# A fused attention and two-layer MoE kernel: three reorderings in its second layer

## The chip, the cores and the metric

The kernel runs on one core of one Trainium2 chip. The metric is the device time of one execution in microseconds; three runs gave a median of 1092.02 (1091.9 to 1092.95). TensorE (PE) multiplies, ScalarE (ACT) and VectorE (DVE) work element by element, SyncE (SP) issues nearly all DMAs. Matmuls read SBUF and write one of eight PSUM banks of 2 KB per partition.

## The reference

With 6016 tokens and 256 channels:

```
qn, kn = q / norm(q over tokens), k / norm(k over tokens)
a = softmax(kn^T qn / tau);  x = v @ a                       # 256 x 256 attention over channels
h = x @ w_in (256 x 2048);   g = h if h>=1, 0 if h<=-1, else (h+1)^2/4;   x = g @ w_out
xn = x / rms(x) * rms_g
out = (silu(xn @ w_gate) * (xn @ w_val)) @ w_out2            # 256 x 1536, then 1536 x 256
```

Everything is float32.

## The kernel before

Tokens are taken in six blocks T = 0 to 5: five of 1024 tokens (two halves of 512) and the last of 896 (two halves of 448). Each layer runs over all blocks in turn. Layer 2 runs from about 547 us to the end of the span. In a block it goes over six pairs j = 0 to 5 of 128-wide slices of the hidden dimension; r = 6 T + j numbers the 36 pairs.

**Products.** A 256 x 256 by 256 x 1024 multiplication is done by Strassen's scheme in Winograd's form: seven products p1, p2, p7, p6, p4, p5, p3 (this order) instead of eight. In layer 2 each pair has two such sets, m = 0 for the gate (`cg`) and m = 1 for the value (`cv`). Every factor is held as a high and a low part (`_hi`, `_lo`), and a product is three matmuls (L1289 to L1291). p1, p6, p5 and p3 write one bank (0 for m = 0, 1 for m = 1), p2 bank 2, p7 and p4 bank 3. As p6 overwrites the sum of p1, ScalarE first copies p1 out (`spare` to `s1`), and likewise p7 to `s7` before p4 and p6 to `s2` before p5. VectorE adds: `combine11` (needs p2 and `s1`, gives `c11_ready`), `combine21` (p4 and `s2`), `combine22` (p5 and `s7`, gives `c22_ready`). p3 waits for `c22_ready`.

**From pair to output.** ScalarE applies Silu to `cg` in three instructions (L710, L718, L722), VectorE multiplies with `cv` (`multiply11`, `multiply2` twice, `multiply12`), then for each quarter (f, h) of the pair ScalarE makes the high part (`h_high`, L541) and VectorE the low part (`h_low`). TensorE multiplies these with `wo2` into banks 4 to 7, one pair behind, in pieces set between the products of the next pair: `piece_wide` (matmuls L1330 to L1332) for blocks 0 to 4 and `piece2` (L1351 to L1355, 256 columns) for the last block, where a piece is (f, c), c a chunk of 128 tokens. Chunks 0 to 3 (NCH = 4) are in banks 4 and 5, chunks 4 to 6 in banks 6 and 7. A piece of chunk 0, 3 or 4 waits for a low part: the first or second `h_lo` for chunk 0, the third for f = 1 and the fourth for f = 0 else.

When the last pair of a block is through, `copy_out(T, 0)` and `copy_out(T, 1)` on ScalarE bring banks 4-5 and 6-7 to SBUF, VectorE transposes them (pairs 2, 3, 3 and 5 of the next block) and SyncE stores them. In the last block there is no transpose; each half is stored behind its copy.

**Order.** Each engine has one instruction stream, written out by hand; an instruction waits at its place on semaphores and holds all behind it. At a block's head (`onto`: j = 0 and T > 0) ScalarE also has parts of the new input (`xc_high`), and in the last pair of a block (`into`) the quarter (1, 0) is left for the next head. Block 0 also prepares the weights of later pairs: VectorE's `wc_low(j, 0)` and `wc_low(j, 1)` are the low parts of 1024 and 768 columns of the weights of pair j.

Of the kernel before, what the change touches and what calls it, by code (L numbers as in the profile page):

```python
# [26 lines left out]
def build(nc, q, k, v, tau, w_in, w_out, w_gate, w_val, w_out2, rms_g, out):  # L27
# [10 lines left out]
    WT = -(-N // WIDE)  # L38
    WLAST = N - (WT - 1) * WIDE
    NCH = BANK // P  # L40
    N1 = PAIRS1 * WT
    N2 = PAIRS2 * WT
# [14 lines left out]
    def chunks(T):  # L57

        return 2 * half(T) // P
# [20 lines left out]
    def pieces_of(T):  # L80

        early = [(f, c) for f in (0, 1) for c in range(min(NCH, half(T) // P))]
        early += [(f, c) for c in range(half(T) // P, NCH) for f in (0, 1)]
        return early + [(f, c) for f in (1, 0) for c in range(NCH, chunks(T))]

    EARLY = 2 * NCH
    CELLS = [(0, 0), (1, 0), (1, 1), (0, 1)]
# [2 lines left out]
    with ExitStack() as ctx:  # L90
# [344 lines left out]
        def _(act):  # L435
# [164 lines left out]
            for n1 in range(N1):  # L600
                T, p = divmod(n1, PAIRS1)
# [79 lines left out]
            for r in range(N2):  # L681
                T, j = divmod(r, PAIRS2)
                n, G, X = half(T), N1 + 2 * r, WT + T
                into, onto = j == PAIRS2 - 1 and T + 1 < WT, j == 0 and T > 0
                if onto:
                    xc_high(X, "p5")
                    xc_high(X, "p3")
                    h_high(r - 1, 1, 0)
                elif r:
                    h_high(r - 1, 1, 1)  # L690
                else:
                    relu(N1 - 1, 3)
                spare(s1, "p1", c11_ready, G, n, 0, s1_ready)
                if onto:
                    h_high(r - 1, 1, 1)
                elif r:
                    h_high(r - 1, 0, 1)
                else:
                    square(N1 - 1, 1)
                spare(s7, "p7", c22_ready, G, n, 3, s7_ready)  # L700
                spare(s2, "p6", c21_ready, G, n, 0, s2_ready)
                if onto:
                    h_high(r - 1, 0, 1)
                if r == 0:
                    xc_high(X, "p3")
                    g_high(N1 - 1, 1)
                if r == 1:
                    copy_y(WT - 1, 1)
                act.wait_ge(c11_ready, G + 1)
                nc.scalar.activation(cg[:, 0, 0:n], cg[:, 0, 0:n], ACT.Silu).then_inc(silu11_ready, 1)  # L710
                if T in (1, 2):
                    if j in (0, 3):
                        y_squares(SUMS1 + 2 * T - 2 + j // 3)
                if r in (1, 3):
                    wo2_high((r + 1) // 2)
                act.wait_ge(c21_ready, G + 1)
                act.wait_ge(c22_ready, G + 1)
                nc.scalar.activation(cg[:, 1, 0:2 * n], cg[:, 1, 0:2 * n], ACT.Silu).then_inc(silu2_ready, 1)  # L718
                act.wait_ge(made["p3"], G + 1)
                if r:  # L720
                    act.wait_ge(h_lo_ready, 4 * r)
                nc.scalar.activation(cg[:, 0, n:2 * n], ps[:, 0, 0:n], ACT.Silu).then_inc(silu12_ready, 1)  # L722
                G += 1
                spare(s1, "p1", c11_ready, G, n, 1, s1_ready)
                if onto:
                    copy_out(T - 1, 0)
                if r == 0:
                    copy_y(WT - 1, 0)
                if into:
                    xc_high(X + 1, "p1")  # L730
                    xc_high(X + 1, "p2")
                spare(s7, "p7", c22_ready, G, n, 3, s7_ready)
                spare(s2, "p6", c21_ready, G, n, 1, s2_ready)
                if into:
                    xc_high(X + 1, "p7")
                    xc_high(X + 1, "p6")
                    xc_high(X + 1, "p4")
                h_high(r, 0, 0)
                if r < 4:
                    wc_high(r + 2, 0)  # L740
                    wc_high(r + 2, 1)
                if T in (2, 3) and j == 0:
                    root_mean_square(T - 1)
                if not into:
                    h_high(r, 1, 0)
                if onto:
                    copy_out(T - 1, 1)
            r = N2 - 1
            h_high(r, 1, 1)
            h_high(r, 0, 1)  # L750
# [4 lines left out]
        def _(dve):  # L755
# [136 lines left out]
            def wc_low(j, part):  # L892
                dve.wait_ge(wc_hi_ready[j], part + 1)
                s = slice(0, 4) if part == 0 else slice(4, 7)
                nc.vector.tensor_tensor(wc_lo[j][:, s], wc_raw[j][:, s], wc_hi[j][:, s].bitcast(F32),
                                        ALU.subtract).then_inc(wc_split[j], 1)
# [225 lines left out]
            for r in range(N2):  # L1122
# [5 lines left out]
                if onto:  # L1128
                    xc_low(X, "p6")
                    multiply2(r - 1, 0)  # L1130
                    multiply2(r - 1, 1)
                    xc_low(X, "p4")
                    h_low(r - 1, 0, 0)
                    multiply12(r - 1)
                    h_low(r - 1, 1, 0)
                    xc_low(X, "p5")
                    h_low(r - 1, 1, 1)
                    xc_low(X, "p3")
                    dve.wait_ge(h_lo_ready, 4 * r - 1)
                    combine11(cg, r, 0)  # L1140
                    combine22(cg, r, 0)
                    combine21(cg, r, 0)
                    h_low(r - 1, 0, 1)
                elif r:
                    multiply2(r - 1, 1)
                    h_low(r - 1, 1, 0)
                    multiply12(r - 1)
                    h_low(r - 1, 1, 1)
                    dve.wait_ge(h_lo_ready, 4 * r - 2)
                    combine11(cg, r, 0)  # L1150
                    h_low(r - 1, 0, 1)
                    if r <= 4:
                        wc_low(r + 1, 0)
                    if T in (1, 2) and j in (1, 4):
                        y_squares_sum(half_sum)
                    if T in (1, 2) and j in (2, 5):
                        sum_channels(half_sum)
                    if T and j == 3:
                        transpose_out(T - 1, 1)
                    combine21(cg, r, 0)  # L1160
                    if r <= 4:
                        wc_low(r + 1, 1)
                    if T and j in (2, 3, 5):
                        transpose_out(T - 1, {2: 0, 3: 2, 5: 3}[j])
                    if T in (1, 2) and j in (1, 4):
                        transpose_sums(half_sum)
                    dve.wait_ge(h_lo_ready, 4 * r - 1)
                    combine22(cg, r, 0)
                else:
                    xc_low(X, "p4")  # L1170
                    xc_low(X, "p5")
                    combine11(cg, r, 0)
                    maximum(N1 - 1, 1)
                    combine21(cg, r, 0)
                    xc_low(X, "p3")
                    combine22(cg, r, 0)
                    g_low(N1 - 1, 1)
# [54 lines left out]
        def _(pe):  # L1232
# [102 lines left out]

            def piece2(r, i):
                T, j = divmod(r, PAIRS2)
                order = pieces_of(T)
                f, c = order[i]
                late = c >= NCH  # L1340
                if c in (0, NCH) or c * P < half(T) < (c + 1) * P:
                    whole = c == 0
                    pe.wait_ge(h_lo_ready, 4 * r + ((2 if f else 1) if whole else (3 if f else 4)))
                if i == (EARLY if late else 0) and j == 0:
                    pe.wait_ge(o_copied, 2 * T - (0 if late else 1))
                dst = ps[:, 4 + c // 2, (c % 2) * C:(c % 2 + 1) * C]
                tok = slice(c * P, (c + 1) * P)
                first = (1 if late else 0) == f
                start, stop = j == 0 and first and c % 2 == 0, j == PAIRS2 - 1 and not first
                u = 2 * j + f  # L1350
                nc.tensor.matmul(dst, h_hi[:, f, tok], wo2_hi[:, u, :], start=start, stop=False,  # L1351
                                 skip_group_check=True)
                nc.tensor.matmul(dst, h_hi[:, f, tok], wo2_lo[:, u, :], start=False, stop=False,  # L1353
                                 skip_group_check=True)
                last = nc.tensor.matmul(dst, h_lo[:, f, tok], wo2_hi[:, u, :], start=False, stop=stop,  # L1355
                                        skip_group_check=True)
                if i in (EARLY - 1, len(order) - 1):
                    last.then_inc(h_used, 1)

            pe.wait_ge(ones_ready, 1)  # L1360
# [141 lines left out]
```

## Time and profile before

| what | value |
|---|---|
| median of three runs | 1092.02 us |
| profiled execution, its own time | 1092.36 us |
| its span (first to last instruction) | 1090.6 us |
| PE busy | 1081.7 us, 99% |
| DVE busy | 869.9 us, 80% |
| ACT busy | 799.9 us, 73% |
| low part `h_lo` on DVE, mean of 144 | 677 ns |
| granted TensorE clock, mean | 1.000 |

Busy time says how long an engine had an instruction under way. Matmuls are pipelined: each lasts longer than the step to the next one, so a short stand-still doesn't show as idle PE but as a larger step between two starts. The queue of weight loads (PEld) shows it as idle time.

### The profile page before, as it was taken

The page shows a single profiled execution, that of the slowest core. Times are in us where ns is not written, and L with a number is a line of the kernel's source. Part 1 is how long each engine was busy: PE and PEld are TensorE (multiplying, and loading weights), DVE is VectorE, ACT ScalarE, POOL GpSimd, SP SyncE. Part 2 cuts the span into 40 slices and gives each one's busy share as a digit, 9 for nine tenths or more (in the row PEclk, how much of TensorE's full clock was granted, in tenths as well). Part 3 has the DMA queues.
Part 4 walks back from the last instruction along what each step waited for, and adds up shares of the span by engine and source line. Part 5 has one row for each costly group of instructions (what it writes and reads, how often), then busy time and mean ns, then how long its engine had stood idle before and what let it go on. Part 6 is the DMA issues. An engine that isn't in the chain of part 4 may idle for free.

```text
span 1090.6 us, 14324 instructions
## 1 busy us (share of the span) xinstructions
PE 1081.7 (99%) x4948; PEld 906.4 (83%) x4948; DVE 869.9 (80%) x1273; ACT 799.9 (73%) x1150; POOL 2.3 (0%) x13
## 2 busy tenths in 40 slices
PE   8999999999999999999999999999999999999998
PEld 7888888888888888888888888888888888888998
DVE  6798987887887887889999887787877878777665
ACT  5598898898898898898986665667567557556554
POOL 0000000000000000000000000000000000000000
PEclk9999999999999999999999999999999999999999
DMA  9812012012012010012231010120111102011012
GB/s 355 301 30 36 4 39 40 0 40 39 1 39 34 1 39 1 1 61 75 58 107 44 1 39 20 20 51 25 37 20 39 18 3 54 1 20 20 1 20 54
DMA packets 109594, 48.77 MB, mean 45 GB/s; under 512 B 85330, under 2 KB 99282, under 8 KB 109522
## 3 DMA queue, kind: packets, MB, share of 16 engines
q1 hardware_dynamic: 108802, 46.81, 15.6%
q10 hardware_dynamic: 720, 1.05, 0.3%
q8 instruction: 39, 0.64, 0.2%
q14 instruction: 33, 0.27, 0.1%
HBM read 35.52 MB, written 12.32 MB: 44 GB/s over the span
## 4 chain that ended last, share of the span: by engine, by line
PE 97%; DVE 2%; DMA 1%; issue 0%; ACT 0%; ACTq 0%; DVEq 0%
PE ps L1289 17%; PE ps L1291 17%; PE ps L1290 17%; PE ps L1309 8%; PE ps L1310 8%; PE ps L1311 8%; PE ps L1330 5%; PE ps L1332 5%; PE ps L1331 5%; PE ps L1363 4%; PE ps L1245 1%; PE ps L1351 1%; PE ps L1353 1%; PE ps L1355 1%; DMA qk_sb<-in_k_dram 1%
## 5 line engine op out<-in xcount | busy, mean ns | idle before, releaser
L437 ACT ACTIVATE s<-ps 128x512 f32<-128x512 f32 (+1 forms) x360 | 210.5, 588 | 34.5 <-PE ps L1291 20.5
L1289 PE MATMUL ps<-xc_hi,wc_hi 128*128 128x512 f32 (+1 forms) x504 | 196.1, 389 | 0.1
L1291 PE MATMUL ps<-xc_hi,wc_lo 128*128 128x512 f32 (+1 forms) x504 | 194.4, 386 | 0.0
L1290 PE MATMUL ps<-xc_lo,wc_hi 128*128 128x512 f32 (+1 forms) x504 | 194.3, 386 | 0.0
L1309 PE MATMUL ps<-g_hi,wo_hi 128*128 128x512 f32 (+1 forms) x384 | 150.1, 391 | 0.2 <-DVE g_lo L830 0.2
L437 ACT ACTIVATE h_hi<-cg 128x512 fp32r<-128x512 f32 (+1 forms) x144 | 88.3, 619 | 83.8 <-DVE cg L928 80.6
L1311 PE MATMUL ps<-g_hi,wo_lo 128*128 128x512 f32 (+1 forms) x384 | 148.1, 386 | 0.0
L1310 PE MATMUL ps<-g_lo,wo_hi 128*128 128x512 f32 (+1 forms) x384 | 148.1, 386 | 0.0
L814 DVE TENSOR_TENSOR h_sb<-ps,s 128x512 f32<-128x512 f32 (+1 forms) x144 | 97.8, 679 | 58.7 <-PE ps L1291 57.8
L830 DVE TENSOR_TENSOR g_lo<-h_sb,g_hi 128x1024 fp32r<-128x1024 f32 (+1 forms) x96 | 114.9, 1197 | 9.3 <-ACT g_hi L437 8.4
L908 DVE TENSOR_TENSOR h_lo<-cg,h_hi 128x512 fp32r<-128x512 f32 (+1 forms) x144 | 97.5, 677 | 30.3 <-ACT h_hi L437 26.5
L814 DVE TENSOR_TENSOR cv<-ps,s 128x512 f32<-128x512 f32 (+1 forms) x108 | 73.2, 678 | 58.5 <-PE ps L1291 52.3
L437 ACT ACTIVATE g_hi<-h_sb 128x1024 fp32r<-128x1024 f32 (+1 forms) x96 | 99.9, 1040 | 22.9 <-DVE h_sb L821 12.4
L1289 PE MATMUL ps<-xc_hi,w1c_hi 128*128 128x512 f32 (+1 forms) x288 | 112.3, 390 | 0.2
L1289 PEld LDWEIGHTS ps<-xc_hi,wc_hi 128*128 128x128 f32 x504 | 94.7, 188 | 21.3 <-ACT s L437 1.8
L1290 PE MATMUL ps<-xc_lo,w1c_hi 128*128 128x512 f32 (+1 forms) x288 | 111.2, 386 | 0.0
L1291 PE MATMUL ps<-xc_hi,w1c_lo 128*128 128x512 f32 (+1 forms) x288 | 111.2, 386 | 0.0
L1291 PEld LDWEIGHTS ps<-xc_hi,wc_lo 128*128 128x128 f32 x504 | 94.7, 188 | 17.8
L1290 PEld LDWEIGHTS ps<-xc_lo,wc_hi 128*128 128x128 f32 x504 | 94.8, 188 | 16.7
L495 ACT ACTIVATE q_sb<-q_sb 128x1024 f32<-128x1024 f32 (+1 forms) x96 | 99.7, 1039 | 1.5
L490 ACT ACTIVATE q_sb<-h_sb 128x1024 f32<-128x1024 f32 (+1 forms) x96 | 79.8, 831 | 20.8 <-DVE h_sb L814 20.5
L814 DVE TENSOR_TENSOR cg<-ps,s 128x512 f32<-128x512 f32 (+1 forms) x108 | 72.8, 678 | 27.5 <-PE ps L1291 25.6
(130 smaller groups left out, 1855.1 us busy)
## 6 DMA issues: line engine op xcount, KB each, us to landing
y_scratch<-y_sb SPq DMA_DIRECT2D x10, 512.0 KB, 3.0
xraw<-y_scratch SPq DMA_DIRECT2D x10, 512.0 KB, 4.3
out_dram<-outT_sb SPq DMA_DIRECT2D x80, 64.0 KB, 1.9
vstage<-in_v_dram SPq DMA_DIRECT2D x64, 64.0 KB, 2.4
qk_sb<-in_q_dram SPq DMA_DIRECT2D x7, 512.0 KB, 11.8
qk_sb<-in_k_dram SPq DMA_DIRECT2D x7, 512.0 KB, 13.4
wo_raw<-in_moe_w_out_dram SPq DMA_DIRECT2D x7, 512.0 KB, 10.2
w_in_raw<-in_moe_w_in_dram SPq DMA_DIRECT2D x4, 512.0 KB, 9.6
```

What stands on the lines that cost most here:

```text
L437: return nc.scalar.activation(dst, src, ACT.Copy, **kw)
L490: nc.scalar.activation(dst, src, ACT.Relu, bias=0.5, scale=0.5).then_inc(relu_ready, 1)
L495: nc.scalar.activation(q_sb[:, rows, 0:n], q_sb[:, rows, 0:n], ACT.Square).then_inc(square_ready, 1)
L814: nc.vector.tensor_tensor(dst, ps[:, bank, 0:n], spare[:, 0:n], ALU.add).then_inc(ready, 1)
L830: nc.vector.tensor_tensor(g_lo[:, rows, 0:n], h_sb[n1 % 2][:, rows, 0:n], g_hi[:, rows, 0:n].bitcast(F32), ALU.subtract).then_inc(g_lo_rea ...
L908: nc.vector.tensor_tensor(h_lo[:, f, cell], cg[:, f, cell], h_hi[:, f, cell].bitcast(F32), ALU.subtract).then_inc(h_lo_ready, 1)
L1289: nc.tensor.matmul(dst, w_h, x_h, start=p in ("p1", "p2", "p7"), stop=False, skip_group_check=True)
L1290: nc.tensor.matmul(dst, w_h, x_l, start=False, stop=False, skip_group_check=True)
L1291: nc.tensor.matmul(dst, w_l, x_h, start=False, stop=True, skip_group_check=True).then_inc(made[p], 1)
L1309: nc.tensor.matmul(dst, wo1_hi[:, u, cols], g_hi[:, qt, 0:n], start=start, stop=False)
L1310: nc.tensor.matmul(dst, wo1_hi[:, u, cols], g_lo[:, qt, 0:n], start=False, stop=False)
L1311: last = nc.tensor.matmul(dst, wo1_lo[:, u, cols], g_hi[:, qt, 0:n], start=False, stop=stop)
```

## The change

Four edits in layer 2. On ScalarE the second half of a finished block's output is copied in pair 1 of the next block, behind the first Silu, instead of at the end of pair 0. At a block's head the high part of quarter (1, 0) of the last pair comes behind `spare(s1)` instead of ahead of it. On VectorE, in pairs 1 to 4 of block 0, `wc_low(r + 1, 1)` comes behind `combine22` instead of ahead of it. And TensorE takes the pieces of the very last pair in another order; the semaphore that lets the first half be copied moves with piece (1, 3).

```diff
+    def final_order():
+
+        order = [(f, c) for f in (0, 1) for c in range(NCH - 1)]
+        order += [(1, NCH), (1, NCH + 1), (0, NCH - 1), (1, NCH - 1)]
+        return order + [piece for piece in pieces_of(WT - 1) if piece not in order]
...
                 if onto:
                     xc_high(X, "p5")
                     xc_high(X, "p3")
-                    h_high(r - 1, 1, 0)
...
                 spare(s1, "p1", c11_ready, G, n, 0, s1_ready)
                 if onto:
+                    h_high(r - 1, 1, 0)
                     h_high(r - 1, 1, 1)
...
                 nc.scalar.activation(cg[:, 0, 0:n], cg[:, 0, 0:n], ACT.Silu).then_inc(silu11_ready, 1)
+                if T and j == 1:
+                    copy_out(T - 1, 1)
...
                 if not into:
                     h_high(r, 1, 0)
-                if onto:
-                    copy_out(T - 1, 1)
...
                     combine21(cg, r, 0)
-                    if r <= 4:
-                        wc_low(r + 1, 1)
...
                     combine22(cg, r, 0)
+                    if r <= 4:
+                        wc_low(r + 1, 1)
...
             def piece2(r, i):
                 T, j = divmod(r, PAIRS2)
-                order = pieces_of(T)
+                order = final_order() if r == N2 - 1 else pieces_of(T)
...
-                if i in (EARLY - 1, len(order) - 1):
+                if i in (order.index((1, NCH - 1)), len(order) - 1):
                     last.then_inc(h_used, 1)
```

The order of the last pair was (0,0) (0,1) (0,2) (1,0) (1,1) (1,2) (0,3) (1,3) (1,4) (1,5) (1,6) (0,4) (0,5) (0,6). It becomes (0,0) (0,1) (0,2) (1,0) (1,1) (1,2) (1,4) (1,5) (0,3) (1,3) (1,6) (0,4) (0,5) (0,6). For the other pairs of the last block the semaphore's place is unchanged.

## Rows read from the trace of the kernel before

**Rows 1.** The page's chain that ended last, by engine.

```profile
PE 97%; DVE 2%; DMA 1%; issue 0%; ACT 0%; ACTq 0%; DVEq 0%
```

**Rows 2.** Waits of the weight loads, 545 to 1091 us: total us, times, longest.

```profile
PEld ps L1289 <- ACT s L437: 1.8, 5, 0.4
PEld ps L1289 <- issue: 1.2, 5, 0.3
PEld ps L1289 <- DVE cg L814: 0.9, 3, 0.4
PEld ps L1289 <- DVE cv L814: 0.8, 2, 0.5
...
```

**Rows 3.** Timeline of PE, head of pair 1, block 2: start, duration.

```profile
745.04 0.39 PE L1291 MATMUL ps<-xc_hi,wc_lo 128*128 128x512 f32 x1
...
747.57 0.39 PE L1330 MATMUL ps<-h_hi,wo_hi 128*128 128x512 f32 x1
```

**Rows 4.** Timeline of PE, head of block 2, pair 0.

```profile
728.59 0.39 PE L1291 MATMUL ps<-xc_hi,wc_lo 128*128 128x512 f32 x1
...
729.95 0.39 PE L1291 MATMUL ps<-xc_hi,wc_lo 128*128 128x512 f32 x1
...
731.64 0.40 PE L1289 MATMUL ps<-xc_hi,wc_hi 128*128 128x512 f32 x1
```

**Rows 5.** Timeline of ACT at rows 3; in brackets idle before, releaser.

```profile
742.78 0.63 ACT L437 ACTIVATE h_hi<-cg 128x512 fp32r<-128x512 f32 x1 [1.43 <-DVE cg L928]
743.32 1.01 ACT L437 ACTIVATE outT_sb<-ps 128x1024 f32<-128x1024 f32 x1
744.22 0.62 ACT L437 ACTIVATE h_hi<-cg 128x512 fp32r<-128x512 f32 x1
744.74 0.59 ACT L437 ACTIVATE s<-ps 128x512 f32<-128x512 f32 x1
```

**Rows 6.** Timeline of ACT, pair 1 of block 3: the second Silu.

```profile
840.39 1.06 ACT L718 ACTIVATE cg<-cg 128x1024 f32<-128x1024 f32 x1 [1.09 <-DVE cg L814]
```

**Rows 7.** Timeline of ACT at rows 4.

```profile
728.93 0.62 ACT L437 ACTIVATE h_hi<-cg 128x512 fp32r<-128x512 f32 x1
729.45 0.58 ACT L437 ACTIVATE s<-ps 128x512 f32<-128x512 f32 x1
729.93 0.62 ACT L437 ACTIVATE h_hi<-cg 128x512 fp32r<-128x512 f32 x1
730.45 1.30 ACT L437 ACTIVATE s<-ps 128x512 f32<-128x512 f32 x2
```

**Rows 8.** Timeline of PEld, pair 4 of block 0: the load of p3.

```profile
614.29 0.19 PEld L1289 LDWEIGHTS ps<-xc_hi,wc_hi 128*128 128x128 f32 x1 [0.37 <-DVE cg L814]
```

**Rows 9.** Timeline of DVE at rows 8.

```profile
612.69 0.95 DVE L895 TENSOR_TENSOR wc_lo<-wc_raw,wc_hi 128x768 fp32r<-128x768 f32 x1
613.55 0.69 DVE L814 TENSOR_TENSOR cg<-ps,s 128x512 f32<-128x512 f32 x1
```

**Rows 10.** Waits of the whole span, those before combinations into `cv`.

```profile
DVE cv L814 <- PE ps L1291: 52.3, 65, 2.7
```

**Rows 11.** Timeline of PE among the last pieces, 256 columns each.

```profile
1083.13 0.28 PE L1355 MATMUL ps<-wo_hi,h_lo 128*128 128x256 f32 x1
...
1083.96 0.28 PE L1355 MATMUL ps<-wo_hi,h_lo 128*128 128x256 f32 x1
```

**Rows 12.** Timeline of ACT at the end: the two output copies.

```profile
1084.64 1.02 ACT L437 ACTIVATE out_sb<-ps 128x1024 f32<-128x1024 f32 x1 [1.73 <-PE ps L1355]
1086.79 0.81 ACT L437 ACTIVATE out_sb<-ps 128x768 f32<-128x768 f32 x1 [1.13 <-PE ps L1355]
```

**Rows 13.** Busy by stretch; the last two columns are DMA share and GB/s.

```profile
1086.60:1088.30 1.70, 0.15 (x2) 0.00 (x0) 0.00 (x0) 0.81 (x1) 0.00 (x0) 1.00 0.92 308
1088.50:1089.80 1.30, 0.00 (x0) 0.00 (x0) 0.00 (x0) 0.00 (x0) 0.00 (x0) 0.98 0.89 303
```

## The prediction

> **What bounds the kernel.** I read the chain of waits first: 97% of the span ends on TensorE [rows 1], and its granted clock stands at full speed in every slice of the page. So a microsecond is won only where TensorE itself stands still, or behind its last matmul. The list of waits of its weight-load queue names those places [rows 2]. For layer 2 the reader should see four short lines, 4.7 us in all. Five waits are for a spare copy on ScalarE (1.8 us), five are put down to "issue" (1.2), three are for a combination into `cg` (0.9), two for one into `cv` (0.8). The change can win from these rows, from one stall among the last matmuls and from the store at the end, hardly from anything else.
>
> What such a wait costs TensorE follows from its matmul starts. Undisturbed, 512-column matmuls start every 0.227 us (six starts from 728.59 to 729.95 [rows 4]). From 745.04 to 747.57 are ten [rows 3], so 2.27 was due and 2.53 went by: 0.26 lost, at one of the "ACT s" waits, which have 0.36 idle each. From 729.95 to 731.64 are seven [rows 4], 1.59 due and 1.69 taken: 0.10 lost, at an "issue" wait of 0.24 each. So 0.10 to 0.14 of an entry is cover (the load normally runs one matmul ahead) and the rest is lost. I use idle minus 0.12.
>
> **Part 1, the second half of the finished output is copied a pair later.** The five "ACT s" waits are product p6 at the head of pair 1 in blocks 1 to 5: p6 overwrites the bank of p1, so it needs `s1`. ScalarE's order there is `h_high` 742.78, `outT_sb` copy 743.32, `h_high` 744.22, `s1` 744.74 to 745.33 [rows 5], so that p6's load, wanted with the start of the matmul ahead at 745.04, gets it some 0.3 late. p1's last matmul started at 743.68 (six starts before 745.04 [rows 3]), so `s1` could have begun near 744.11 and the copy (0.90 to the next start) is what makes it late. Without it `h_high` starts near 743.4, `s1` ends near 744.70, and the load wants it at 745.04: 0.3 to spare. All five waits go: 1.8 - 5 x 0.12 = 1.2 by the list, 5 x 0.26 = 1.3 by the example. I take 1.25.
>
> The copy itself (1.01 us, five of them) lands behind the first Silu of pair 1, before the Silu of 1024 elements. In that place ScalarE is idle for 1.09 us in the block where it is busiest (a table load stands in front of it) [rows 6]. So it costs nothing; if that cover were gone, the second Silu would be 1 us late, and what waits for it are `silu12` and then product p1 of the next pair, more than 6 us on. The copy's own waits (pieces of the last pair done, earlier stores landed) are met long before. Its followers: the pieces that reuse its banks come in the second half of pair 1, some 4 us after it; the transposes on VectorE come in pairs 3 and 5, and SyncE's stores behind them. None is near. Bounds: 0 (something else holds `s1` at the same moment) to 1.4 gained.
>
> **Part 2, at a block's head `h_high(r-1,1,0)` behind `s1`.** The five "issue" waits are p6 again, in pair 0. ScalarE runs `h_high` 728.93, `s1` 729.45, `h_high` 729.93, `s7` 730.45 [rows 7]. p1's last matmul starts 728.59 and takes 0.39 [rows 4]; with 0.04 for the semaphore `s1` can begin at 729.02 and end at 729.60, 0.43 earlier than now. p6's load wanted it at 729.95 and got it at 730.03 plus the semaphore. The waits go: 1.2 - 5 x 0.12 = 0.6.
> But what goes behind pays: `s1` at 729.02, then the two `h_high` at 729.50 and 730.02 (starts 0.48 and 0.52 apart, as now), then `s7` at 730.54, 0.09 later than before, ready at 731.13 and seen at 731.17. p4's matmul starts at 731.64, its load is wanted one matmul earlier, 731.41, and 0.1 earlier still since p6 no longer waits: 731.31. 0.14 to spare in a block of 512; in the last block the matmuls are shorter (448) and the margin is about zero. I book 0.6 less 0.05 for that: 0.55. Bounds: 0 (the wait moves wholly to p4) and 0.65. On VectorE the low part that waits for this `h_high` stands behind `multiply12`, about 0.4 after it is ready; nothing there.
>
> **Part 3, the weight's second low part behind `combine22`.** Product p3 waits for `c22`. In pair 4 VectorE does the low part 612.69 and the combination 613.55, and p3's load idles 0.37 until 614.29 [rows 8, 9]. p5's last matmul starts seven matmuls ahead of the undisturbed p3 (614.18), at 612.59; 0.39 for it and 0.1 to VectorE give 613.08 as the combination's new start, 613.77 its end, and p3's load wants it at 613.95. The wait goes: 0.37 - 0.12 = 0.25. The other two "cg" entries share 0.53 [rows 2]: one is the same pattern in pair 1, the other belongs to a later block. Pair 1 gives 0.26 - 0.12, with its rounding 0.1; pairs 2 and 3 show no wait. Together 0.35. What stands behind on VectorE comes 0.3 to 0.7 later (the gap between the combinations is now empty), and runs into idle time of VectorE before the combinations into `cv` (65 entries, 0.8 us on the mean [rows 10]), so at most some 0.3 us shows at `c11`, which TensorE wants half a pair, 7 us, later. The weight itself is needed in the next pair, 7 us on. Bounds: -0.3 (a late `cv` combination costs one wait) to 0.36.
>
> **Part 4, the last pair's blocks in another order.** Piece (0,3) waits for the last `h_lo`. Three starts from 1083.13 take 0.83 instead of 3 x 0.12 [rows 11]: 0.47 lost. Two late blocks (six matmuls, 0.72) now stand before it, and these need only the third `h_lo`. The fourth let TensorE go at 1083.6 and takes 0.68 on the page's mean, so the third was there by 1082.9, before they start at 1083.25. The whole 0.47 goes, on TensorE. How much of it reaches the end is another matter. The first half's signal is now six matmuls later and 0.47 earlier: 1084.64 becomes 1084.89, so its store starts 0.25 later; the second copy goes from 1086.79 to 1086.33 (ScalarE is free at 1085.91), its store 0.46 earlier [rows 12]. The DMA engines are 0.92 busy from 1086.60 to 1088.30 with the first store and 0.89 from 1088.50 to 1089.80 with the second [rows 13]. The first stream now runs 1086.85 to 1088.55, the second is ready at 1088.05 and finds the engines taken. Joined they take 1.7 x 0.92 + 1.3 x 0.89 = 2.72 us if perfectly packed, 3.0 if not: end between 1089.57 and 1089.85, against 1089.80. Gain between -0.05 and 0.23; I take 0.15. Upper bound if the streams don't hinder each other: 0.46.
> The Trainium skill bears on this ("DMA: Bandwidth & Descriptors"). Its section "Anatomy of one DMA" gives a fixed cost plus bytes over a rate for each transfer; taken for each alone, the whole 0.46 would arrive and the sum would be 0.3 larger. Its section "Queues, rings and completion order" has the descriptors of one issuing engine consumed in ring order, so that the second store stands behind the first; by that rule 0.15 holds. The trace before has the two streams apart, so no row decides it.
>
> **Sum.** 1.25 + 0.55 + 0.35 + 0.15 = 2.3 us. The profiled execution took 1092.36 us (span 1090.6), 0.34 above the median of the runs shown. With the change that is 1090.06, and the median 1092.02 becomes 1089.7. 2.3 us are 0.21%, right at the 0.2% (2.2 us, below 1089.84) that a measurement of this kernel can tell from no change.
>
> **Rivals.**
> A, the tail gives all: the streams overlap freely, 0.46 for 0.15: 1089.4. For it: the second store is smaller (384 against 512 KB). Against: 0.9 busy engines. Chance 0.12.
> B, part 2 swaps `s1` for `s7`: TensorE waits at p4 as long as it did at p6. For it: margins of 0.14 and less. Against: a slip of 0.09 only. Gain 1.75: 1090.3. Chance 0.18.
> C, part 1 doesn't do what it says: `h_high(r,1,1)` and `s1` are held by VectorE's `multiply2` rather than by the copy, and the five waits stay. Against: 742.78 to 744.22 has no idle entry on ScalarE. Gain 1.05: 1091.0. Chance 0.1.
> D, slower: at the five block heads the delayed `h_high(r-1,1,0)` (728.93 to 729.50, 0.57 late) holds VectorE's queue: its low part, two low parts of the input, then `combine11` and `combine22`, on which p3 waits. Price 0.57 a head, 1.14 if ScalarE and VectorE then wait on each other in turn; it decides from 0.46 a head (2.3 / 5). 5 x 0.57 - 2.3 = 0.5 slower, 1092.6, up to 5 x 1.14 - 2.3 = 3.4 slower, 1095.4. Against: VectorE's low part has 0.4 of slack. Chance 0.05.
> The forecast has the remaining 0.55, its own range 1089.3 to 1090.2.
>
> **Numbers.** The range holds A, the forecast and B, and reaches toward C: 1089.1 to 1090.9. Faster by over 0.2%: two thirds of the forecast (0.37), nearly all of A (0.11), a little of B: 0.51. Slower: over 0.2% only the upper part of D: 0.03. The rest, 0.46, within.
>
> **What would show it.** Weight-load waits in layer 2 without the five "ACT s" and the five "issue" entries, one "cg" wait left of three, `cv` unchanged (0.8), and no gap behind 1083.1. A wait of p4 behind `s7` near 731.3 or in the last block means B. At the end two DMA stretches without a gap. The forecast is wrong if the entries go and the span doesn't follow by about 2.1 us.

## The result, and the profile after

| | before | after |
|---|---|---|
| median of 13 runs each | 1092.25 us (1090.58 to 1092.95) | 1089.62 us (1088.52 to 1091.7) |
| profiled execution, span | 1090.6 us | 1087.9 us |
| PE, DVE, ACT busy | 1081.7, 869.9, 799.9 us | 1080.0, 869.1, 802.7 us |

The ratio is 0.9977 with a 95% interval of 0.9969 to 0.9984: 2.5 us faster, between 1.7 and 3.4. 2.3 us and 1089.7 were forecast.

The weight-load waits of the kernel after in layer 2 (us in total, times, longest; the lines of the kernel are six higher than before) answer to [rows 2]:

```profile
PEld ps L1295 <- DVE cv L820: 0.7, 2, 0.4
PEld ps L1295 <- DVE cg L820: 0.3, 1, 0.3
```

The five "ACT s", the five "issue" and two of the three "cg" entries are gone, and nothing has come in their place. What was 4.7 us is 1.0.

ScalarE at the head of block 2, pair 0, in the kernel after, then at the head of pair 1, then where the copy now stands (start, duration; in brackets the idle time ahead):

```profile
727.97 0.60 ACT L443 ACTIVATE s<-ps 128x512 f32<-128x512 f32 x1
728.47 1.14 ACT L443 ACTIVATE h_hi<-cg 128x512 fp32r<-128x512 f32 x2
729.51 1.10 ACT L443 ACTIVATE s<-ps 128x512 f32<-128x512 f32 x2
...
741.60 1.23 ACT L443 ACTIVATE h_hi<-cg 128x512 fp32r<-128x512 f32 x2 [1.43 <-DVE cg L934]
742.93 0.60 ACT L443 ACTIVATE s<-ps 128x512 f32<-128x512 f32 x1
...
746.88 0.63 ACT L716 ACTIVATE cg<-cg 128x512 f32<-128x512 f32 x1
747.42 1.01 ACT L443 ACTIVATE outT_sb<-ps 128x1024 f32<-128x1024 f32 x1
748.58 1.06 ACT L726 ACTIVATE cg<-cg 128x1024 f32<-128x1024 f32 x1
```

Against [rows 5] the two high parts now run into each other and `s1` follows. Between the Silus the copy takes what was idle [rows 6], and the second Silu starts 0.15 behind it. TensorE beside it:

```profile
727.54 0.39 PE L1297 MATMUL ps<-xc_hi,wc_lo 128*128 128x512 f32 x1
...
728.90 0.39 PE L1297 MATMUL ps<-xc_hi,wc_lo 128*128 128x512 f32 x1
...
730.49 0.39 PE L1295 MATMUL ps<-xc_hi,wc_hi 128*128 128x512 f32 x1
...
743.86 0.39 PE L1297 MATMUL ps<-xc_hi,wc_lo 128*128 128x512 f32 x1
...
746.13 0.39 PE L1336 MATMUL ps<-h_hi,wo_hi 128*128 128x512 f32 x1
```

The first three answer to [rows 4]: the seven steps behind the second take 1.59 us, not 1.69. The last two answer to [rows 3]: ten steps in 2.27, not 2.53. Neither stretch has a late start left.

VectorE in pair 4 of block 0 (against [rows 9]): the combination stands first, 0.35 idle ahead of it, and the low part behind:

```profile
612.71 0.69 DVE L820 TENSOR_TENSOR cg<-ps,s 128x512 f32<-128x512 f32 x1 [0.35 <-PE ps L1297]
613.32 0.95 DVE L901 TENSOR_TENSOR wc_lo<-wc_raw,wc_hi 128x768 fp32r<-128x768 f32 x1
```

And the end, ScalarE's two copies and the stretches with DMA share and GB/s in the last two columns, against [rows 12, 13]:

```profile
1082.34 1.02 ACT L443 ACTIVATE out_sb<-ps 128x1024 f32<-128x1024 f32 x1 [2.00 <-PE ps L1361]
1083.78 0.81 ACT L443 ACTIVATE out_sb<-ps 128x768 f32<-128x768 f32 x1 [0.41 <-PE ps L1361]
```

```profile
1084.30:1085.90 1.60, 0.00 (x0) 0.00 (x0) 0.00 (x0) 0.29 (x1) 0.00 (x0) 1.00 1.01 335
1085.90:1087.20 1.30, 0.00 (x0) 0.00 (x0) 0.00 (x0) 0.00 (x0) 0.00 (x0) 1.00 0.83 294
```

The copies start 1.44 us apart instead of 2.15, and the two streams touch. The joined stream begins 0.84 us behind the last matmul's start (1083.46) and lasts 2.90 us. The forecast had that start at 1086.01 (1086.47 less 0.46) and the stream's at 1086.85, also 0.84 behind, and its end 2.7 to 3.0 later.

Since the runs of one kernel scatter by more than a part is worth, I also compare the starts of the same matmuls in each profile. Three stretches: A, from one at the beginning of layer 2 (547.05 in the kernel before) to one in pair 2 of the last block (1028.74); B, from there to 1076.15; C, from there to the last matmul's start; and the tail, from that start to the start of the span's last record. What came before layer 2 scatters from profile to profile in code that is the same (by 0.7 us, in four_stores by 2 us), and is left out. The last column is worked out from the rounded ones and good to 0.02.

| profile | A | B | C | tail | sum against before |
|---|---|---|---|---|---|
| before | 481.69 | 47.41 | 10.33 | 4.05 | |
| after | 479.41 | 47.41 | 9.86 | 4.37 | -2.43 |
| p1_only | 480.35 | 47.41 | 10.33 | 4.05 | -1.34 |
| p2_only | 481.01 | 47.41 | 10.33 | 4.04 | -0.69 |
| p3_only | 481.33 | 47.41 | 10.31 | 4.04 | -0.39 |
| p4_only | 481.74 | 47.79 | 9.88 | 4.38 | +0.31 |
| p4_again | 481.73 | 47.79 | 9.88 | 4.38 | +0.30 |
| copy_first | 481.51 | 47.79 | 9.88 | 4.39 | +0.09 |
| copy_first_again | 481.49 | 47.41 | 9.86 | 4.37 | -0.35 |
| no_first_store | 479.48 | 47.41 | 9.86 | 4.03 | -2.70 |
| act_store | 479.37 | 47.41 | 9.86 | 4.37 | -2.47 |
| best | 479.35 | 47.41 | 9.86 | 3.16 | -3.70 |
| four_stores | 479.35 | 47.41 | 9.86 | 3.15 | -3.71 |
| best2 | 479.03 | 47.41 | 9.86 | 3.15 | -4.03 |

### The profile page after: what moved, and what is told of

Same layout as the page of the kernel before. It is cut to its first block, busy times and chain, and to the rows that moved or that the text cites. A ratio compares the mean times of both kernels' runs of the same rounds, so it can differ in the third digit from the quotient of the medians.

```text
span 1087.9 us, 14324 instructions
## 1 busy us (share of the span) xinstructions
PE 1080.0 (99%) x4948; PEld 907.4 (83%) x4948; DVE 869.1 (80%) x1273; ACT 802.7 (74%) x1150; POOL 2.3 (0%) x13
## 4 chain that ended last, share of the span: by engine, by line
PE 97%; DVE 1%; DMA 1%; issue 0%; ACT 0%; ACTq 0%; DVEq 0%
PE ps L1295 17%; PE ps L1296 17%; PE ps L1297 17%; PE ps L1315 8%; PE ps L1316 8%; PE ps L1317 8%; PE ps L1338 5%; PE ps L1336 5%; PE ps L1337 5%; PE ps L1369 4%; PE ps L1251 1%; PE ps L1361 1%; PE ps L1357 1%; PE ps L1359 1%; DMA qk_sb<-in_k_dram 1%
```

## The experiments

### One part at a time

The first four runs are the kernel before with one part of the diff each (their diffs are that part, as printed ahead of the prediction).

> The kernel before with part 1 alone (second output half copied in pair 1, behind the first Silu). Theory (the copy in front of s1 held p6 at the head of pair 1, and fits into ScalarE's idle time in its new place): the five 'ACT s' entries of the weight loads (1.8 us) are gone, all other entries of layer 2 stay, the step from the first matmul of layer 2 to the last is 1.25 us shorter (1.2 to 1.4), the time 1.25 us under the kernel before. Rival C (multiply2 on VectorE held s1): the entries stay at 1.8 us and the time does not move. Rival E (the gain needs part 2 with it, since both move ScalarE's work at a block's head): under 0.8 us.

Measured: 1091.05 us, ratio 0.9986 (0.9977 to 0.9996). The waits, as [rows 2] has them:

```profile
PEld ps L1289 <- issue: 1.2, 5, 0.3
PEld ps L1289 <- DVE cg L814: 0.9, 3, 0.4
PEld ps L1289 <- DVE cv L814: 0.7, 2, 0.5
PEld ps L1351 <- DVE h_lo L908: 0.4, 1, 0.4
```

The "ACT s" entries are gone, the others stay, and A is 1.34 shorter. C (rival) and E are out.

> The kernel before with part 2 alone (at a block's head the high part of quarter (1,0) behind s1). Theory: the five 'issue' entries (1.2 us) are gone and the matmul stream of layer 2 is 0.6 us shorter (0.5 to 0.7); the 'ACT s' entries stay at 1.8. Rival B (the wait moves from s1 at p6 to s7 at p4): five new entries near 1 us and 0 to 0.2 us won.

Measured: 1091.93 us, ratio 0.9993 (0.9984 to 1.0002), which by itself doesn't tell it from the kernel before. In the profile:

```profile
PEld ps L1289 <- ACT s L437: 1.8, 5, 0.4
PEld ps L1289 <- DVE cg L814: 0.9, 3, 0.4
PEld ps L1289 <- DVE cv L814: 0.7, 2, 0.4
```

No "issue" entry, none new, A 0.68 shorter. Rival B is out, in the last block too.

> The kernel before with part 3 alone (the weight's second low part behind combine22 in pairs 1 to 4). Theory: two of the three 'DVE cg' entries are gone, 0.9 us becomes 0.3, and the matmul stream is 0.35 us shorter. Rival (what stands behind on VectorE is late instead): the 'DVE cv' entries grow from 0.8 us by 0.3 or more and the stream is as long as before.

Measured: 1092.03 us, ratio 0.9995 (0.9985 to 1.0004). "DVE cg" is down to 0.3 us in 1 entry, "DVE cv" stands at 0.7 in 2, A is 0.36 shorter. What VectorE does later there shows in no wait of TensorE.

> The kernel before with part 4 alone (other order of the last pair's blocks). Theory (the second store's packets find the DMA engines busy with the first): the matmul stream is 0.47 us shorter, but the stretch from the last matmul's start to the end of the span grows from 4.10 us to 4.4, so that 0.15 us (0 to 0.25) arrives. Rival A (the stores overlap freely): that stretch stays 4.10 and 0.46 us arrives.

Measured: 1091.82 us, ratio 0.999 (0.9981 to 1.0). C is 0.45 shorter and the tail 0.33 longer, as the theory had it; 0.12 arrives. So rival A is out: the tail did not stay as it was. But B is 0.38 longer in this profile and A has 0.05 more, so that the matmul stream and tail of this profile are no shorter at all. That was not expected; it is taken up below (p4_again).

### Is a later pair needed for the copy?

The kernel after, with the copy in pair 0 again, but ahead of the high part behind which it stood before:

```diff
-                if T and j == 1:
-                    copy_out(T - 1, 1)
...
+                if onto:
+                    copy_out(T - 1, 1)
                 if not into:
                     h_high(r, 1, 0)
```

> The kernel after, with the second output half copied in pair 0 again, but ahead of h_high(r,1,0) instead of behind it; ScalarE is idle for 1.43 us in front of that h_high in the kernel before. Theory (the copy can't start before the last pieces of the old block are through, near the end of pair 0, so the idle time ahead of it is of no use; only a later place frees s1): the five 'ACT s' entries are back with about 1.8 us, 1.25 us slower than the kernel after. Rival F (it is enough to take the copy out of the way of s1 by using the idle time in pair 0, a later pair isn't needed): no 'ACT s' entries, same time as the kernel after.

Measured: 1092.36 us, ratio 1.0 (0.9991 to 1.001): all that the kernel after had won is gone, twice what the theory expected by the times, and 1.7 times by stretch A (below). ScalarE there, and its waits:

```profile
741.90 1.03 ACT L443 ACTIVATE outT_sb<-ps 128x1024 f32<-128x1024 f32 x1 [1.39 <-PE ps L1338]
742.83 1.14 ACT L443 ACTIVATE h_hi<-cg 128x512 fp32r<-128x512 f32 x2
743.87 0.59 ACT L443 ACTIVATE s<-ps 128x512 f32<-128x512 f32 x1
744.81 0.63 ACT L443 ACTIVATE h_hi<-cg 128x512 fp32r<-128x512 f32 x1 [0.35 <-DVE cg L941]
745.34 1.07 ACT L443 ACTIVATE s<-ps 128x512 f32<-128x512 f32 x2
```

```profile
PEld ps L1295 <- ACT s L443: 3.1, 10, 0.4
```

The copy waits 1.39 us for the last pieces of the old block (L1338), so the idle time ahead of it is not used: F is out. `s1` is late again, five entries. And five more: the high part of (1, 0) now comes 0.9 later, VectorE's low part behind it too, with it `multiply12` (L941), for which the next high part waits 0.35; behind that stands `s7`, and p4 waits. A is 2.1 longer than in the kernel after, against 1.25 expected: the theory had the place right and had counted five waits of ten (B, 0.38 longer in this profile, is taken up below).

### What bounds the tail?

Two versions of the kernel after. In the first the store of the first half is left out:

```diff
             for i, (a, b) in enumerate(((0, NCH), (NCH, chunks(T)))):
+                if i == 0:
+                    continue
                 sp.wait_ge(o_copied, 2 * T + i + 1)
...
-            sp.wait_ge(out_stored, STORED * (WT - 1) + 32)
+            sp.wait_ge(out_stored, STORED * (WT - 1) + 16)
```

> The kernel after without the store of the first half of the last block (512 KB are left out of the output); all else equal. Theory (the second store's packets wait for the first's): its stretch from the last matmul's start to the end goes from 4.44 us back to about 4.1 us, 0.33 us less. Rival (that stretch is the second store's own fixed time): it stays 4.44.

Measured: 1089.35 us, ratio 0.9973 (0.9962 to 0.9983); tail 4.03. (The expectation counts the tail up to the end of the span, the table up to the last record's start, some 0.05 less.) Alone, the same 384 KB land sooner; this is the profile's list of issues, first this run, then the kernel with part 4 alone, in which both stores run:

```profile
out_dram<-out_sb SPq DMA_DIRECT2D x1, 384.0 KB, 2.5
```

```profile
out_dram<-out_sb SPq DMA_DIRECT2D x1, 512.0 KB, 3.0
out_dram<-out_sb SPq DMA_DIRECT2D x1, 384.0 KB, 2.9
```

In the second version ScalarE issues the second store:

```diff
             copy_out(WT - 1, 1)
+            act.wait_ge(o_copied, 2 * WT)
+            act.dma_start(out[(WT - 1) * WIDE + NCH * P:(WT - 1) * WIDE + chunks(WT - 1) * P, :].rearrange(
+                "(b p) c -> p b c", p=P), out_sb[:, NCH:chunks(WT - 1), :]).then_inc(out_stored, 16)
```

> The kernel after with the second store of the last block issued by ScalarE instead of SyncE, so that it doesn't stand behind the first in one ring. Theory G (the DMA engines themselves are full, whichever ring): the stretch from the last matmul's start to the end stays 4.4 us (4.3 to 4.5), both stores finishing late. Rival H (order in the ring holds it): the stretch is 4.1 us.

Measured: 1089.98 us, ratio 0.998 (0.9971 to 0.9989); tail 4.37, as with one ring. Its list of issues and its stretches:

```profile
out_dram<-out_sb SPq DMA_DIRECT2D x1, 512.0 KB, 3.0
out_dram<-out_sb ACTq DMA_DIRECT2D x1, 384.0 KB, 2.9
```

```profile
1084.70:1086.20 1.50, 0.00 (x0) 0.00 (x0) 0.00 (x0) 0.32 (x1) 0.00 (x0) 1.00 0.98 326
1086.20:1087.60 1.40, 0.00 (x0) 0.00 (x0) 0.00 (x0) 0.00 (x0) 0.00 (x0) 1.00 0.88 307
```

So the order in one ring doesn't hold the second store (H is out). Both streams together move no more than some 330 GB/s, with the 16 engines 0.98 busy (G). Whether the engines themselves or the memory behind them set that rate, these runs don't separate.

### A better tail, and one wait more

If the engines are the limit, the first bytes have to leave sooner and fewer may be left for the end. In `four_stores` each bank is copied and stored by itself, and the last pair's blocks are ordered so that bank after bank is finished:

```diff
+        order = [(0, 0), (0, 1), (0, 2), (1, 0), (1, 1), (1, 2), (1, 4), (1, 5), (0, 3), (1, 3), (0, 4), (0, 5),
+                 (1, 6), (0, 6)]
...
+                if r == N2 - 1:
+                    if order[i] in ((1, 1), (1, 3), (0, 5), (0, 6)):
+                        last.then_inc(bank_done, 1)
...
-            copy_out(WT - 1, 0)
-            copy_out(WT - 1, 1)
+            for i in range(4):
+                m = min(2, chunks(WT - 1) - 2 * i) * C
+                act.wait_ge(bank_done, i + 1)
+                if i == 0:
+                    act.wait_ge(out_stored, STORED * (WT - 1))
+                copy(out_sb[:, 2 * i:2 * i + 2, :].rearrange("p n c -> p (n c)")[:, 0:m],
+                     ps[:, 4 + i, 0:m]).then_inc(bank_copied, 1)
```

(SyncE then issues four stores, one behind each copy; those lines are left out here.) `best` also has `combine22(cv)` ahead of `combine21(cv)` in pair 0 of block 0; `best2` has `h_low(0, 0, 0)` behind `combine21(cv)` there instead.

> The kernel after with two further edits. The last block is copied and stored bank by bank in four steps (banks 4, 5, 6, 7; order of the last pair's blocks so that each bank is finished in turn), and in pair 0 of block 0 combine22 into cv stands ahead of combine21. Theory: the first store's packets start some 2.3 us earlier, the last one has 128 KB instead of 384, the stretch from the last matmul's start to the end becomes 2.5 us instead of 4.44 (-1.9), and one of the two 'DVE cv' entries (0.4 us) goes (-0.25): 2.1 us faster than the kernel after, 4.6 faster than before. Rival: each store pays a fixed time in the queue one behind the other (4 x 2 us), and the stretch grows to 6 us or more; or the swap only moves the wait to product p7 of the next pair.

Measured: 1088.27 us, ratio 0.9965 (0.9952 to 0.9977). The tail is 3.16 instead of 4.37, 1.2 won where 1.9 was expected. The stretches of `best`:

```profile
1082.50:1083.40 0.90, 0.90 (x9) 0.90 (x9) 0.00 (x0) 0.60 (x1) 0.00 (x0) 1.00 0.87 291
1083.40:1084.20 0.80, 0.77 (x7) 0.56 (x5) 0.00 (x0) 0.60 (x1) 0.00 (x0) 1.00 0.00 0
1084.30:1086.30 2.00, 0.00 (x0) 0.00 (x0) 0.00 (x0) 0.29 (x1) 0.00 (x0) 1.00 0.96 327
```

The first bank leaves early, then the engines stand idle for 0.8 us, since the second bank isn't complete; the other 640 KB run in one piece and set the end. My estimate had overlooked that they stay bound by the DMA rate (327 GB/s). What the new order of blocks and what the four smaller stores each give of the 1.2 us, no run separates. The swap won nothing: the wait of p3 is gone, and two have come in the next pair, 0.47 at p6 and 0.16 at p4. Counted from the start of layer 2 and against `four_stores`, combination 21 is 0.7 later, both `multiply2`, the high parts and `s1` 0.3 later, and TensorE, which no longer waits at p3, wants `s1` some 0.3 earlier:

```profile
564.41 0.19 PEld L1307 LDWEIGHTS ps<-xc_hi,wc_hi 128*128 128x128 f32 x1 [0.47 <-ACT s L447]
```

> The kernel with four stores at the end, without the swap of combine22 and combine21 that the run 'best' also had. Theory (the swap only moved the wait from p3 to p6 of the next pair): the matmul stream of layer 2 is as long as the kernel after's (545.26 us), with two 'DVE cv' entries and no 'ACT s' entry; the stretch behind the last matmul's start is 3.16 us instead of 4.37, so 1.2 us faster than the kernel after. Rival (the swap did win, and something else in 'best' lost it): the stream is longer than 545.5.

Measured: 1088.54 us, ratio 0.9966 (0.9952 to 0.9979). A is the same as with the swap (479.35), the tail 3.15, two "cv" entries, no "ACT s" of layer 2. The theory holds.

> The kernel with four stores, and in pair 0 of block 0 the low part h_low(0,0,0) behind combine21 into cv. VectorE idles 0.70 us in front of that low part, waiting for ScalarE, while p4 is done; combine21 fits into that idle time, so combine22 comes 0.6 earlier and p3 does not wait, and multiply2 is not late either. Theory: one 'DVE cv' entry is left (0.3), no 'ACT s' entry, the stream is 0.35 us shorter than with four stores alone (544.9), 1.55 us faster than the kernel after. Rival (whatever is moved there, the wait comes back in the next pair, as in 'best'): a new entry of about 0.5 us and the stream stays 545.2.

Measured: 1087.89 us, ratio 0.9963 (0.995 to 0.9975). VectorE, first in the kernel after, then in `best2`:

```profile
559.32 0.69 DVE L914 TENSOR_TENSOR h_lo<-cg,h_hi 128x512 fp32r<-128x512 f32 x1 [0.70 <-ACT h_hi L443]
559.92 1.28 DVE L820 TENSOR_TENSOR cv<-ps,s 128x512 f32<-128x512 f32 x2
```

```profile
559.03 0.69 DVE L829 TENSOR_TENSOR cv<-ps,s 128x512 f32<-128x512 f32 x1
559.64 0.68 DVE L923 TENSOR_TENSOR h_lo<-cg,h_hi 128x512 fp32r<-128x512 f32 x1
560.34 0.69 DVE L829 TENSOR_TENSOR cv<-ps,s 128x512 f32<-128x512 f32 x1
```

The idle 0.70 is used; the low part itself comes 0.1 later, no new wait appears, and A is 0.32 shorter than in `four_stores`. This is the fastest version: by the traces 1.6 us under the kernel after, 4.0 under the one before.

### Two profiles again

> The same kernel as 'p4_only', profiled a second time. There a half pair of the last block took 6.826 us of matmul starts instead of the 6.773 of most other profiles, 0.42 us over that block, which hid the 0.46 won among the last pieces. If that is a state of the single execution, this profile most likely has 6.773 and a stream 0.46 us under the kernel before's (547.6); if it belongs to this kernel's code or data placement, it has 6.826 again.

Measured: 1092.24 us in a single run. B is 47.79 again: the expectation of 47.41 was wrong.

> The same kernel as 'copy_first', profiled a second time; its first profile had the 6.826 us too. State of the execution: 6.773 here, stream 0.42 us shorter, the ten waits unchanged (3.1 us). Property of the kernel: 6.826 again.

Measured: 1091.97 us in a single run; B 47.41, A with its waits as in the first profile. So the same kernel has shown both. Whether p4_only has it more often than others, two profiles can't say.

## Why the prediction was right

Time, sign and each mechanism came out. The price of a wait, idle minus 0.12, was read from two stretches of matmul starts. For the waits that went, idle minus what the stream gained is between 0.10 and 0.15.

To set the parts against the forecast, a little scatter has to come off. Up to 566 us, ahead of pair 1 of block 0 and so of every edit in layer 2, the profiles of p1_only, p2_only and p3_only are already 0.05 ahead of the kernel before's (p4_only too), and the kernel after's is 0.03 ahead. Most of it lies at the first "cv" wait, 0.49 us in the kernel before and 0.43 to 0.48 in these. Where parts 1 and 2 begin, in block 1, it has become 0.02 for p1_only and 0.07 for p2_only.

**Part 1**, 1.25 forecast, 1.34 measured alone, 1.32 without the scatter. `s1` was to begin 0.43 after the start of p1's last matmul and end 0.3 ahead of need; in the kernel after it runs 742.93 to 743.53 and the load wants it at 743.86. The copy costs nothing in its new place, as reckoned. That the place matters more than five waits, copy_first showed: 0.9 us in that queue costs a wait at p6 and one at p4.

**Part 2**, 0.55 forecast, 0.68 measured, 0.61 without the scatter. The term that was off is the 0.05 booked for p4, which wasn't needed: the five waits alone give 1.22 - 5 x 0.12 = 0.62. `s7` starts 1.54 us behind `s1`, against the 1.52 reckoned, and ends at 730.10, when the load wants it at 730.26: 0.16 to spare where I had 0.14. The last block, where I saw no margin, shows no wait either.

**Part 3**, 0.35 forecast, 0.36 measured (0.35 before rounding), 0.30 without the scatter: 0.10 in pair 1 and 0.26 in pair 4 as reckoned, of which 0.06 is lost again further on, in no wait that the list shows. So the 0.36 is in part luck. In pair 4 the combination starts at 612.71. That is the 613.08 reckoned less what the kernel after is ahead at that point, 0.27 from before layer 2 and 0.1 from pair 1.

**Part 4**, 0.47 on TensorE and 0.15 at the end forecast, 0.46 and 0.14 measured. The first copy starts 1.12 us ahead of the last matmul's start, in the forecast as in the trace. The prediction cites two rules. The Trainium skill's fixed cost plus bytes for each transfer ("DMA: Bandwidth & Descriptors", section "Anatomy of one DMA", which gives it for DMAs that GpSimd issues) would have had the same 384 KB land after the same time. The list of issues has 2.9 us beside another store and 2.5 alone. The Trainium skill's ring order (same page, section "Queues, rings and completion order") led to 0.15, near the 0.14 measured. But two rings change nothing here (act_store), so the order isn't what holds the second store: by that rule the number came out by luck. The sum behind the 0.15 didn't use it; it went by the engines' busy share, and that is what the runs bear out.

**The sum** is 2.43 by the matmul starts, of which 2.28 is the stream ahead of the last pieces. The parts alone add up to 1.34 + 0.68 + 0.36 = 2.38 there, 0.1 more than together. Without the scatter they are 1.32 + 0.61 + 0.30 = 2.23 against 2.28 - 0.03 = 2.25, so within 0.02 the parts add up. The span fell by 2.7, the rest being scatter of the code ahead of layer 2.

Rival A is excluded by the tail of p4_only and of the kernel after (0.33 and 0.32 longer), B by p2_only, C by p1_only. D never came near: there is no wait of p3 at a block's head. What remains weak is the margin: the interval of the ratio (0.9969 to 0.9984) reaches over the 0.2% from both sides, and no timing alone would have told the four parts apart; the traces do.

## What to carry to other kernels

On a kernel that one engine holds at 99%, list that engine's weight-load waits, price each by the starts of the matmuls around it, and look in the releasing engine's queue for the instruction that nobody needs yet. A copy is best put where its engine already waits for another, and the slack to look at is that of everything behind it in the queue: here 0.9 us in the wrong place cost two waits a block. At the end of this kernel two thirds of the matmul time won (0.46) were given back because two stores then ran into each other; finishing and storing bank after bank, with the first bytes sooner, gave 1.2.

## What the runs showed of the hardware

In three of fourteen profiles (p4_only twice, copy_first once of twice) the same 42 matmuls of half a pair in the last block, 21 of 448 columns and 21 of 256, took 6.826 us between starts instead of 6.773, at the full granted clock (1.0), with no wait in any list: 0.38 us in stretch B. It begins near 1019 us, in pair 1 of that block, and not at its head, and holds to the last pieces. In p4_only about 0.10 us of it falls into stretch A, where the profile had been 0.06 ahead of the kernel before's: hence the 0.05 more in A. The same 14 steps of 448 columns, in copy_first and then in copy_first_again:

```profile
1046.27 0.37 PE L1295 MATMUL ps<-xc_hi,wc_hi 128*128 128x448 f32 x1
...
1049.17 0.37 PE L1297 MATMUL ps<-xc_hi,wc_lo 128*128 128x448 f32 x1
```

```profile
1046.36 0.37 PE L1295 MATMUL ps<-xc_hi,wc_hi 128*128 128x448 f32 x1
...
1049.20 0.36 PE L1297 MATMUL ps<-xc_hi,wc_lo 128*128 128x448 f32 x1
```

That is 2.90 us against 2.84, or 0.207 a step instead of 0.203. Steps of 256 columns were 0.119 in both, and the blocks of 512 columns had 0.227 in either. It is no property of the code alone, since copy_first showed both; its cause stays open, and it is as large as part 3 or 4 of this change.
